# LSH attention before two mixtures of experts: V held stationary over split probabilities, the turned tile handled one tile later, and q and k prepared side by side

## The chip, the core and the metric

The kernel runs on one core of a Trainium2 chip. The metric is the device time of the whole program in microseconds (us); lower is better. The median is taken over several runs.

## The reference

For 2 batches x 8 heads (16 heads), 768 rows and head size 64, attention is masked by locality-sensitive hashing, and its output goes through two expert layers:

```python
q_bits = einsum('bhsd,dk->bhsk', q, proj) > 0      # 6 bits; k_bits alike
mask = q_bucket[:, :, :, None] == k_bucket[:, :, None, :]
scores = where(mask, 0.125 * (q @ k.T), -1e9)
attn = softmax(scores)                             # sum + 1e-9
x = (attn @ v)                                     # to [1536, 512]
x = moe_top2(x); out = moe_top1(x)                 # 8 experts, 512 -> 1024 -> 512
```

## The kernel before

Each engine runs its own queue in order, and waits in it for counts that the others raise. The order of work is written out by hand. H = 16 heads are done one after another (`over_heads`), each as QT = 6 tiles of 128 query rows (j = 0 to 5; n counts tiles over all heads). While head h is computed, the operands of head h+1 are prepared in U = 6 prep units, one a tile.

fp32 values are carried through TensorE's faster fp32r form as a high part (rounded by a copy to fp32r) and a low part (the value minus the high part).

- **Prep** (L1024, L548, L696, L448). SP loads q and k of a head four times in all (each twice, side by side, so that a transpose gives two copies on 64 partitions each). Units 0 to 3 transpose half of k or q (3 transposes); ScalarE copies the high part (`copy_unit`), VectorE subtracts the low part, GpSimd copies q's high part to its other place (`q_copy`). Units 4 and 5 ("bits") multiply by the hash projection in four matmuls, of 128, 64, 128 and 64 contraction rows, and VectorE turns signs into mask operands with two instructions of 12 partitions.
- **Scores** (L1051). Per tile four fp32r matmuls of 384 columns into one of two PSUM pairs.
- **stats** (L720) on VectorE: the row maximum, whether the row has a match, the bias. **expo** (L557) on ScalarE: exp with the row sum.
- **turn** (L1063): six fp32 transposes of the probabilities into `pt_ps`. **evac** (L565, L731): three of four halves are copied to `probsT` by ScalarE, one of four by VectorE.
- **weigh** (L1074): six fp32 matmuls, the turned probabilities stationary, V moving with 64 columns; each appears as two records. Output: 128 rows x 64 into `o_ps`.
- **head_out** (L743): one VectorE instruction a head scales by the inverse row sums into `x_sb`.

TensorE's order per tile is the heart of it:

```python
scores(n, j, h, hp)
prep_unit(h + 1, 1 - hp, j)
weigh(n - 2, ...)          # two tiles late
turn(n - 1, (j - 1) % 2)   # one tile late
```

SP's queue also holds `load_v`, and clears of scratch in HBM (2.5 MB every second head, `clear`, `clear_y`). After attention, routing (L1115) and the expert layers (L1175) follow; their weights are copied and split by ScalarE (`high_part`) and GpSimd (`low_part`) from the moment that ScalarE has left the attention loop.

## Time and profile before

| what | value |
|---|---|
| median of 3 runs | 1034.82 us (1034.65 to 1037.06) |
| profiled execution | 1035.75 us, span of its trace 1033.9 us |
| TensorE matmul busy (PE) | 936.5 us, 91% |
| VectorE busy (DVE) | 587.9 us, 57% |
| ScalarE busy (ACT) | 340.3 us, 33% |
| GpSimd busy (POOL) | 410.1 us, 40% |
| mean DMA rate | 153 GB/s |

The span runs from the first to the last instruction of one profiled execution. Busy shares are means over stages of different kinds: attention until about 348 us, routing, then two expert layers. PEld is the loading of stationary operands, which overlaps matmuls. TensorE's ends are modelled, so spacings between starts tell more than durations.

### The profile page before, as it was taken

What the parts mean: (1) busy time and instruction counts of PE and PEld (TensorE: products, weight loads), DVE (VectorE), ACT (ScalarE), POOL (GpSimd) and SP (SyncE); (2) the same over time, 40 slices, a digit from 0 to 9 for tenths busy, and PEclk for the clock granted to TensorE, in tenths of its full rate; (3) what the DMA queues carried; (4) which work ended last, traced back from release to release, by engine and by line L of the source; (5) the groups of instructions that cost most, each with busy time, mean ns of one, the idle gap of its engine ahead of it and who ended that gap; (6) DMA issues with size and microseconds to landing.
All of it is one profiled execution on the core that took longest, in us unless ns stands there. A gap on an engine that the chain in (4) does not pass through costs nothing. (4 is left out here: it accounts for less than half of the span.)

```text
span 1033.9 us, 19204 instructions
## 1 busy us (share of the span) xinstructions
PE 936.5 (91%) x5502; PEld 793.0 (77%) x5503; DVE 587.9 (57%) x1136; ACT 340.3 (33%) x548; POOL 410.1 (40%) x251
## 2 busy tenths in 40 slices
PE   6999999999999938999999999999854999999980
PEld 4889988988898726888888888888643788888860
DVE  5777777777777474544445544454367454444432
ACT  2655555565555410422121111120212134342000
POOL 1000000000000547966152433331955889896004
PEclk9999999999999967999999999999976999999995
DMA  8351543435514525655252534332765677774107
GB/s 264 95 156 38 147 138 70 139 89 124 142 38 171 203 98 207 238 191 189 75 181 84 170 102 141 122 131 87 231 210 189 216 239 254 234 252 147 47 31 243
DMA packets 116173, 158.31 MB, mean 153 GB/s; under 512 B 57904, under 2 KB 59952, under 8 KB 116144
## 3 DMA queue, kind: packets, MB, share of 16 engines
q1 hardware_dynamic: 83280, 70.37, 22.3%
q10 hardware_dynamic: 26624, 67.12, 19.9%
q0 software_dynamic: 6240, 20.45, 6.1%
q8 instruction: 16, 0.26, 0.1%
q14 instruction: 13, 0.11, 0.0%
HBM read 104.43 MB, written 53.48 MB: 153 GB/s over the span
## 5 line engine op out<-in xcount | busy, mean ns | idle before, releaser
L463 POOL TENSOR_TENSOR wring<-stage,wring 128x1024 f32 (+1 forms) x128 | 302.3, 2395 | 197.1 <-ACT wring L618 197.0
L618 ACT ACTIVATE wring<-stage 128x1024 f32 (+1 forms) x128 | 135.4, 1061 | 429.7 <-POOL wring L463 213.8
L1203 PE MATMUL bank<-wring,xT_hl 128*128 x352 | 142.7, 405 | 5.2 <-DVE xT_hl L936 5.2
L1083 PE MATMUL bank<-raw,work 128*128 128x64 f32 x1152 | 143.6, 275 | 3.2 <-ACT work L569 3.2
L1083 PEld LDWEIGHTS bank<-raw,work 128*128 128x128 f32 x1152 | 135.9, 191 | 12.9 <-issue 10.9
L1220 PE MATMUL bank<-wring,hT_hl 128*128 x352 | 141.6, 402 | 3.2 <-DVE hT_hl L955 3.2
L453 POOL TENSOR_TENSOR wring<-wring,ones 64x384 fp32r<-64x384 f32 x32 | 26.2, 819 | 287.3 <-ACT wring L554 287.3
L1205 PE MATMUL bank<-wring,xT_hl 128*128 x352 | 138.8, 394 | 0.0
L1204 PE MATMUL bank<-wring,xT_hl 128*128 x352 | 137.9, 392 | 0.0
L1222 PE MATMUL bank<-wring,hT_hl 128*128 x352 | 137.8, 391 | 0.0
L1221 PE MATMUL bank<-wring,hT_hl 128*128 x352 | 137.1, 390 | 0.0
L962 DVE COPY work<-bank 128x512 f32<-128x512 f32 x44 | 30.5, 694 | 178.2 <-PE bank L1222 168.5
L561 ACT ACTIVATE work<-bank,stat 128x768 f32<-128x768 f32 x96 | 95.2, 991 | 101.8 <-DVE stat L728 101.8
L722 DVE TENSOR_REDUCE stat<-bank 128x1 f32<-128x768 f32 x96 | 91.8, 956 | 59.7 <-PE bank L1060 58.5
L943 DVE TENSOR_SCALAR work<-bank 128x512 f32<-128x512 f32 x88 | 60.9, 692 | 108.2 <-PE bank L1205 108.2
L1203 PEld LDWEIGHTS bank<-wring,xT_hl 128*128 128x128 f32 x352 | 66.8, 190 | 18.6 <-issue 6.2
L1071 PE MATMUL bank<-ident,work 128*128 128x128 f32 x576 | 79.9, 275 | 0.6 <-ACT work L569 0.6
L1220 PEld LDWEIGHTS bank<-wring,hT_hl 128*128 128x128 f32 x352 | 66.1, 188 | 16.1 <-issue 3.7
L1205 PEld LDWEIGHTS bank<-wring,xT_hl 128*128 128x128 f32 x352 | 66.6, 189 | 14.8
L1222 PEld LDWEIGHTS bank<-wring,hT_hl 128*128 128x128 f32 x352 | 66.1, 188 | 14.7
L1204 PEld LDWEIGHTS bank<-wring,xT_hl 128*128 128x128 f32 x352 | 67.0, 190 | 13.0
L1221 PEld LDWEIGHTS bank<-wring,hT_hl 128*128 128x128 f32 x352 | 66.3, 188 | 12.7
(171 smaller groups left out, 1290.6 us busy)
## 6 DMA issues: line engine op xcount, KB each, us to landing
stage<-in_moe_w_dram ACTq DMA_DIRECT2D x128, 512.0 KB, 4.0
ys<-work SPq DMA_DIRECT2D x44, 256.0 KB, 3.4
work<-xs SPq DMA_DIRECT2D x40, 256.0 KB, 3.5
xs<-stage SPq DMA_DIRECT2D x7, 1024.0 KB, 4.5
ys<-stage SPq DMA_DIRECT2D x7, 1024.0 KB, 8.2
raw<-in_k_dram SPq DMA_DIRECT2D x32, 192.0 KB, 3.6
raw<-in_q_dram SPq DMA_DIRECT2D x32, 192.0 KB, 3.8
xs<-stage SPq DMA_DIRECT2D x7, 512.0 KB, 5.2
```

Source lines behind the costliest of these rows:

```text
L463: nc.gpsimd.tensor_tensor(wring[:, bass.ds(at + DC * F, GW)], stage[:, j % STAGES, :], wring[:, bass.ds(at, GW)].bitcast(F32), ALU.subtrac ...
L561: nc.scalar.activation(probs[par].rearrange("p (b c) -> p b c", b=2), s_ps[par][:, :, 0:HALF], ACT.Exp, bias=stat[:, par, 2:3], scale=stat ...
L618: nc.scalar.activation(wring[:, bass.ds(parity * SLOT + high_at(j), GW)], stage[:, j % STAGES, :], ACT.Copy).then_inc(w_high, 1)
L722: vec.tensor_reduce(stat[:, par, 0:1], s_ps[par][:, :, 0:HALF], AX.XY, ALU.max).then_inc(s_max, 1)
L1071: ins = nc.tensor.transpose(pt_ps[:, half, i * P:(i + 1) * P], probs[par][:, c:c + P], ident[:])
L1083: ins = mm(o_ps[:, j * D:(j + 1) * D], probsT[j % 2][:, i * P:(i + 1) * P], vraw[:, hp, i], start=i == 0, stop=i == QT - 1)
L1203: mm(o, xT_hl[:, 0, c, :], wh, start=c == 0, stop=False)
L1204: mm(o, xT_hl[:, 0, c, :], wl, start=False, stop=False)
L1205: ins = mm(o, xT_hl[:, 1, c, :], wh, start=False, stop=c == DC - 1)
L1220: mm(y_ps[:], hT_hl[:, 0, c, :], wh, start=c == 0, stop=False)
L1221: mm(y_ps[:], hT_hl[:, 0, c, :], wl, start=False, stop=False)
L1222: ins = mm(y_ps[:], hT_hl[:, 1, c, :], wh, start=False, stop=c == FC - 1)
```

## The change

Only the attention stage is edited.

- **Loads and prep.** q and k are loaded once each, side by side in `qk_raw`, so that one transpose turns both. U is 4: two units of three transposes, for both q and k, then two bits units of three matmuls with 128 contraction rows. ScalarE writes high parts to `qk_top` (`top_part`), VectorE low parts to `qk_rest`. Six DMAs on SP's queue (`put_split`), SBUF to SBUF, 64 partitions x 768 columns each, carry them to `q_hl`, `q_hb`, `k_hh`, `k_lb`; one more (`put_bits`, 12 partitions) carries q's half of the bits, which VectorE writes by one instruction instead of two. The next head's scores wait for all seven (`qk_put`). `q_copy` is gone.
- **Probabilities.** `turn` is now two tiles late. ScalarE copies the high part of both halves (`pT_high`), VectorE subtracts the low part in one instruction of 768 columns (`pT_low`). Turning the next tile waits for it (`pt_rdy`).
- **Weighing.** V is split by GpSimd (`split_v`, four instructions of 192 columns a head) with high and low part side by side as a 128-column stationary operand. For each half head (three tiles, 384 columns) twelve fp32r matmuls multiply it by the high and the low part of the turned probabilities, four of them in each tile. The result has on its partitions the sum with V's high part (0 to 63) and with V's low part (64 to 127).
- **Output.** ScalarE copies it to SBUF (`o_copy`), `turn_back` multiplies it as the stationary operand by `fold`, two stacked identities, which turns it back and adds the two halves, and `head_out` scales it, twice a head, three tiles each.
- **stats** negates in the maximum, and its third step is a product of two columns in SBUF.

The diff, cut; its pieces stand in the order layout, SP, GpSimd, ScalarE, VectorE, TensorE. Removed bodies that are in the listing above are left out, as are the start-up and the last tiles, which repeat the same calls.

```diff
--- before.py
+++ after.py
...
 k_lb = [ring_part(3), ring_part(7)]
+qk_top = ring_part(11)
+qk_rest = ring_part(12)
+late = wring[:, SLOT:2 * SLOT]
+TRIO = 3 * P
+pT_top = [late[:, i * QT * TRIO:(i + 1) * QT * TRIO].rearrange("p (c n) -> p c n", n=TRIO) for i in (0, 1)]
+pT_rest = [late[:, i * QT * TRIO:(i + 1) * QT * TRIO].rearrange("p (c n) -> p c n", n=TRIO) for i in (2, 3)]
+v_hl = [late[:, (16 + i) * S:(17 + i) * S].rearrange("p (c x) -> p c x", x=2 * D) for i in range(2)]
+assert 4 * QT * TRIO <= 16 * S and 18 * S <= SLOT and QT == 2 * KH and KH == 3
 probs = [work[:, i * S:(i + 1) * S] for i in range(2)]
-probsT = [work[:, (2 + i) * S:(3 + i) * S] for i in range(2)]
+o_flat = [work[:, 2 * S + i * TRIO:2 * S + (i + 1) * TRIO] for i in range(2)]
+fold = work[:, 3 * S:3 * S + D]
...
+o_ps = banks[3][:, 0, 0:TRIO]
+misc_ps = banks[3][:, 1, :]
...
-PREP = [("k", 0), ("q", 0), ("k", 1), ("q", 1), ("bits", 0), ("bits", 1)]
-U = len(PREP)
...
+U = 4
+PUTS = 7
+S_O0 = 2
...
     def load_qk(h):
-        for raw_rows, t in ((kraw, k), (qraw, q)):
-            for r in range(2):
-                sp.dma_start(raw_rows[:, :, r], head_rows(t, h)).then_inc(qk_ld, 16)
+        for at, t in ((0, q), (D, k)):
+            sp.dma_start(qk_raw[:, :, at:at + D], head_rows(t, h)).then_inc(qk_ld, 16)
...
+    def put(to, at, n, t, row):
+        sp.dma_start(to[at:at + n, :].bitcast(F32), t[row:row + n, :].bitcast(F32)).then_inc(qk_put, 16)
+    def put_split(h, par):
+        sp.wait_ge(prep_ev, h * U + 2)
+        put(q_hl[par], 0, D, qk_top, 0)
+        put(k_hh[par], 0, D, qk_top, D)
+        put(q_hl[par], D, D, qk_rest, 0)
+        put(k_hh[par], D, D, qk_top, D)
+        put(q_hb[par], 0, D, qk_top, 0)
+        put(k_lb[par], 0, D, qk_rest, D)
+    def put_bits(h, par):
+        sp.wait_ge(prep_ev, h * U + 4)
+        put(q_hb[par], D, 2 * BITS, k_lb[par], QB)
...
+    put_split(0, 0)
     load_qk(1)
+    put_bits(0, 0)
...
+    def next_head(h, par):
+        put_split(h + 1, 1 - par)
+        load_qk(h + 2)
+        put_bits(h + 1, 1 - par)
+        sp.wait_ge(v_rdy, h * 2 + 2)
+        load_v(h + 2, par)
     with sp.Fori(0, (H - 2) // 2) as i:
         for par in range(2):
...
+            next_head(i * 2 + par, par)
         for m in range(2):
             clear(m, i * share[m], share[m])
         clear_y(0, i * share[0], share[0])
+    put_split(H - 1, 1)
+    put_bits(H - 1, 1)
...
+    def split_v(h, par, part):
+        c = slice(part % 2 * KH, (part % 2 + 1) * KH)
+        vr = vraw[:, par, c]
+        if part < 2:
+            if part == 0:
+                pool.wait_ge(v_ld[par], (h // 2) * 16 + 16)
+                if not (isinstance(h, int) and h < 2):
+                    pool.wait_ge(s_pv, h * 2 - 2)
+            one = ones[:, 0:KH * D].rearrange("p (c d) -> p c d", d=D) if KH * D <= P else \
+                ones[:, 0:1].unsqueeze(1).broadcast_to([P, KH, D])
+            nc.gpsimd.tensor_tensor(v_hl[par][:, c, 0:D], vr, one, ALU.mult).then_inc(v_top, 1)
+        else:
+            pool.wait_ge(v_top, h * 2 + (part - 1))
+            nc.gpsimd.tensor_tensor(v_hl[par][:, c, D:2 * D], vr, v_hl[par][:, c, 0:D].bitcast(F32),
+                                    ALU.subtract).then_inc(v_rdy, 1)
+    def head(h, hp):
+        for j in range(4):
+            split_v(h, hp, j)
+    over_heads(pool, head)
...
+    def top_part(h, u):
+        act.wait_ge(prep_mm, h * U + (u + 1))
+        nc.scalar.activation(qk_top[:, cols(u)], prep_bank(h, u)[:, 0:HALF], ACT.Copy).then_inc(prep_top, 1)
...
+    def pT_high(n, hh, j):
+        for half in range(2):
+            act.wait_ge(pt_mm, n * 2 + (half + 1))
+            if half == 0 and not (isinstance(hh, int) and hh < 2):
+                act.wait_ge(s_pv, hh - 1)
+            at = j % KH * P
+            nc.scalar.activation(pT_top[j // KH][:, half * KH:(half + 1) * KH, at:at + P],
+                                 pt_ps[:, half, 0:HALF].rearrange("p (c n) -> p c n", n=P),
+                                 ACT.Copy).then_inc(pt_top, 1)
+    def o_copy(hh, par):
+        act.wait_ge(s_pv, hh + 1)
+        nc.scalar.activation(o_flat[par], o_ps, ACT.Copy).then_inc(o_cp, 1)
...
     def head(h, hp):
         for j in range(QT):
             n = h * QT + j
-            if not last(h):
-                copy_unit(h + 1, 1 - hp, j)
+            if j >= 2:
+                pT_high(n - 2, h * 2 + (j - 2) // KH, j - 2)
+            elif not first(h):
+                pT_high(n - 2, h * 2 - 1, QT - 2 + j)
+            if j in (1, 4) and not first(h):
+                o_copy(h * 2 - (2 if j == 1 else 1), 0 if j == 1 else 1)
+            if not last(h) and j < 2:
+                top_part(h + 1, j)
             expo(n, j % 2, j, hp)
-            if j or not first(h):
-                evacs(n - 1, (j - 1) % QT)
     over_heads(act, head)
-    evacs(H * QT - 1, QT - 1)
+    for j in (QT - 2, QT - 1):
+        pT_high((H - 1) * QT + j, 2 * H - 1, j)
+    o_copy(2 * H - 2, 0)
+    o_copy(2 * H - 1, 1)
...
+    link(vec.tensor_tensor(fold, ident[:, 0:D], ident[:, D:P], ALU.add))
+    vec.engine_nop().then_inc(s_o, S_O0)
...
-        what, half = PREP[u]
+        half = u % 2
         c = cols(half)
         bank = prep_bank(h, u)
...
+        if u < 2:
+            dve.wait_ge(prep_top, h * 2 + (u + 1))
+            ins = vec.tensor_tensor(qk_rest[:, c], bank[:, 0:HALF], qk_top[:, c].bitcast(F32), ALU.subtract)
         else:
             dve.wait_ge(prep_mm, h * U + (u + 1))
...
+            b = slice(D, PW)
+            ins = vec.tensor_scalar(k_lb[par][b, c], bank[b, 0:HALF], bit_rule[b, 2:3], bit_rule[b, 3:4],
+                                    ALU.is_gt, ALU.mult)
         ins.then_inc(prep_ev, 1)
...
+        vec.tensor_reduce(stat[:, par, 0:1], s_ps[par][:, :, 0:HALF], AX.XY, ALU.max,
+                          negate=True).then_inc(s_max, 1)
+        dve.wait_ge(s_max, n + 1)
+        vec.tensor_scalar(stat[:, par, 1:2], stat[:, par, 0:1], BIG / 2, SCALE, ALU.is_lt,
+                          ALU.mult).then_inc(s_scale, 1)
+        dve.wait_ge(s_scale, n + 1)
+        vec.tensor_tensor(stat[:, par, 2:3], stat[:, par, 0:1], stat[:, par, 1:2],
+                          ALU.mult).then_inc(s_stat, 1)
+    def pT_low(n, j):
+        dve.wait_ge(pt_top, n * 2 + 2)
+        at = j % KH * P
+        vec.tensor_tensor(pT_rest[j // KH][:, :, at:at + P].rearrange("p (b c) n -> p b c n", b=2),
+                          pt_ps[:, :, 0:HALF].rearrange("p b (c n) -> p b c n", n=P),
+                          pT_top[j // KH][:, :, at:at + P].bitcast(F32).rearrange("p (b c) n -> p b c n", b=2),
+                          ALU.subtract).then_inc(pt_rdy, 1)
...
+    def head_out(h, hp, half):
+        if half == 0:
+            dve.wait_ge(s_rinv, h * 2 + 2)
+        dve.wait_ge(o_back, h * 2 + (half + 1))
         xs = x_sb[:].rearrange("p b t h d -> p (b t) (h d)")
+        to = xs[:, bass.ds(h // HB * QT + half * KH, KH), bass.ds(h % HB * D, D)]
+        vec.tensor_tensor(to, misc_ps[:, 0:KH * D].rearrange("p (t d) -> p t d", d=D),
+                          rinv[:, hp, half * KH:(half + 1) * KH].unsqueeze(2).broadcast_to([P, KH, D]),
+                          ALU.mult).then_inc(s_o, 1)
     def head(h, hp):
         for j in range(QT):
             n = h * QT + j
             stats(n, j % 2)
-            if j == 0 and not first(h):
-                inverse_sums(h - 1, 1 - hp)
-            if not last(h):
+            if j >= 2:
+                pT_low(n - 2, j - 2)
+            elif not first(h):
+                pT_low(n - 2, QT - 2 + j)
+            if not last(h) and j < U:
                 prep_unit(h + 1, 1 - hp, j)
...
+            if not first(h):
+                if j == U - 1:
+                    inverse_sums(h - 1, 1 - hp)
+                if j >= U:
+                    head_out(h - 1, 1 - hp, j - U)
     over_heads(dve, head)
+    for j in (QT - 2, QT - 1):
+        pT_low((H - 1) * QT + j, j)
     inverse_sums(H - 1, (H - 1) % 2)
-    head_out(H - 1, (H - 1) % 2)
+    for half in range(2):
+        head_out(H - 1, (H - 1) % 2, half)
...
-        what, half = PREP[u]
+        half = u % 2
         if not first(h):
-            pe.wait_ge(prep_ev, h * U + u)
+            if u:
+                pe.wait_ge(prep_ev, h * U + u)
+            elif not (isinstance(h, int) and h < 2):
+                pe.wait_ge(s_o, h * 2 - (4 - S_O0))
...
         c = cols(half)
         bank = prep_bank(h, u)
-        to = bank[0:QB + 2 * BITS, 0:HALF]
-        if what in ("k", "q"):
+        if u < 2:
             if u == 0:
-                pe.wait_ge(qk_ld, h * 64 + 64)
-            rows = kraw if what == "k" else qraw
+                pe.wait_ge(qk_ld, h * 32 + 32)
             for i in range(KH):
-                ins = nc.tensor.transpose(bank[:, i * P:(i + 1) * P],
-                                          rows[:, half * KH + i].rearrange("p r d -> p (r d)"), ident[:])
+                ins = nc.tensor.transpose(bank[:, i * P:(i + 1) * P], qk_raw[:, half * KH + i], ident[:])
         else:
...
+            to = bank[0:PW, 0:HALF]
+            mm(to, p_h, qk_top[:, c], start=True, stop=False)
+            mm(to, p_h, qk_rest[:, c], start=False, stop=False)
+            ins = mm(to, p_l, qk_top[:, c], start=False, stop=True)
         ins.then_inc(prep_mm, 1)
     def scores(n, j, h, hp):
         if not (isinstance(n, int) and n < 2):
             pe.wait_ge(s_exp, n - 1)
+        if j == 0:
+            pe.wait_ge(qk_put, h * (16 * PUTS) + 16 * PUTS)
+            pe.wait_ge(prep_ev, h * U + U)
...
     def turn(n, par):
         pe.wait_ge(s_exp, n + 1)
+        if not (isinstance(n, int) and n < 1):
+            pe.wait_ge(pt_rdy, n)
         for half in range(2):
-            if not (isinstance(n, int) and n < 1):
-                pe.wait_ge(pt_b if half else pt_a, n)
             for i in range(KH):
                 c = (half * KH + i) * P
                 ins = nc.tensor.transpose(pt_ps[:, half, i * P:(i + 1) * P], probs[par][:, c:c + P], ident[:])
             ins.then_inc(pt_mm, 1)
...
+    def weigh(hh, b, h, hp, part):
+        if part == 0:
+            pe.wait_ge(v_rdy, h * 2 + 2)
+            pe.wait_ge(pt_rdy, hh * KH + KH)
+            if not (isinstance(hh, int) and hh == 0):
+                pe.wait_ge(o_cp, hh)
+        for i in (2 * part, 2 * part + 1):
+            mm(o_ps, v_hl[hp][:, i], pT_top[b][:, i], start=i == 0, stop=False)
+            ins = mm(o_ps, v_hl[hp][:, i], pT_rest[b][:, i], start=False, stop=i == QT - 1)
+        if part == 2:
+            ins.then_inc(s_pv, 1)
+    def turn_back(hh, b, h):
+        pe.wait_ge(o_cp, hh + 1)
+        if b:
+            pe.wait_ge(s_o, h * 2 + (S_O0 + 1))
+        elif isinstance(h, int) and h >= H - 2:
+            pe.wait_ge(s_o, h * 2 + S_O0)
+        else:
+            pe.wait_ge(prep_ev, h * U + 3 * U)
+        for i in range(KH):
+            ins = mm(misc_ps[:, i * D:(i + 1) * D], o_flat[b][:, i * P:(i + 1) * P], fold, start=True, stop=True)
+        ins.then_inc(o_back, 1)
...
-    pe.wait_ge(dve_c, 20)
-    for u in range(4, U):
...
     def head(h, hp):
         for j in range(QT):
             n = h * QT + j
             scores(n, j, h, hp)
-            if not last(h):
+            if j >= 2:
+                turn(n - 2, j % 2)
+            elif not first(h):
+                turn(n - 2, j % 2)
+            if j == QT - 1:
+                weigh(h * 2, 0, h, hp, 0)
+            elif not first(h):
+                if j < 2:
+                    weigh(h * 2 - 2, 0, h - 1, 1 - hp, j + 1)
+                else:
+                    weigh(h * 2 - 1, 1, h - 1, 1 - hp, j - 2)
+            if not last(h) and j < U:
                 prep_unit(h + 1, 1 - hp, j)
...
+            if not first(h) and j >= U:
+                turn_back(h * 2 - 2 + (j - U), j - U, h - 1)
     over_heads(pe, head)
...
```

## Rows read from the trace of the kernel before

**Rows 1.** Windows: stretch, length, busy PE, PEld, DVE, ACT, POOL, clock, DMA share, GB/s.

```profile
22.00:32.00 10.00, 10.00 (x71) 9.00 (x69) 7.91 (x18) 6.50 (x14) 1.64 (x2) 1.00 0.90 307
...
175.00:225.00 50.00, 49.66 (x370) 44.65 (x371) 37.61 (x81) 28.35 (x59) 3.28 (x4) 1.00 0.37 99
```

**Rows 2.** TensorE's waits, 25 to 330 us: total, times, longest.

```profile
PE bank L1083 <- ACT work L569: 2.7, 15, 0.3
```

**Rows 3.** Timeline of TensorE: start, duration, engine, line, operation.

```profile
204.86 0.42 PE L1059 MATMUL bank<-wring 128*128 128x384 f32 x1
...
205.11 0.34 PE L1060 MATMUL bank<-wring 76*128 76x384 f32 x1
...
205.65 0.49 PE L1039 MATMUL bank<-ident,raw 128*128 128x128 f32 x3
...
205.98 1.45 PE L1083 MATMUL bank<-raw,work 128*128 128x64 f32 x12
...
207.27 0.82 PE L1071 MATMUL bank<-ident,work 128*128 128x128 f32 x6
...
207.85 0.42 PE L1059 MATMUL bank<-wring 128*128 128x384 f32 x1
...
214.24 0.42 PE L1059 MATMUL bank<-wring 128*128 128x384 f32 x1
...
215.29 0.17 PEld L1045 LDWEIGHTS bank<-wring 64*108 64x108 f32 x1 [0.26 <-issue]
...
218.32 0.42 PE L1059 MATMUL bank<-wring 128*128 128x384 f32 x1
...
225.39 0.42 PE L1059 MATMUL bank<-wring 128*128 128x384 f32 x1
```

**Rows 4.** VectorE by line and shape, 25 to 375 us.

```profile
L713 DVE TENSOR_SCALAR wring<-bank,bit_rule 12x384 fp32r<-12x384 f32 x30 | 20.6, 687 | 0.5
...
L791 DVE COPY work<-bank 128x512 f32<-128x512 f32 x12 | 8.2, 691 | 9.4 <-PE bank L1125 9.4
```

**Rows 5.** Timeline of VectorE, ScalarE and GpSimd.

```profile
206.75 0.82 POOL L453 TENSOR_TENSOR wring<-wring,ones 64x384 fp32r<-64x384 f32 x1 [13.33 <-ACT wring L554]
...
207.03 0.55 DVE L728 SCALAR_TENSOR_TENSOR stat<-stat 128x1 f32<-128x1 f32 x1
...
208.21 0.56 DVE L749 TENSOR_TENSOR x_sb<-bank,rinv 128x384 f32 x1
...
208.68 0.55 DVE L735 COPY work<-bank 128x384 f32<-128x384 f32 x1
...
209.15 0.95 DVE L722 TENSOR_REDUCE stat<-bank 128x1 f32<-128x768 f32 x1
...
210.32 0.16 DVE L728 SCALAR_TENSOR_TENSOR stat<-stat 128x1 f32<-128x1 f32 x1
...
210.59 0.99 ACT L561 ACTIVATE work<-bank,stat 128x768 f32<-128x768 f32 x1 [0.94 <-DVE stat L728]
...
211.58 0.86 ACT L569 ACTIVATE work<-bank 128x384 f32<-128x384 f32 x2
```

**Rows 6.** Timeline of SP's queue: DMA issues.

```profile
212.72 1.25 SPq L328 DMA_DIRECT2D raw<-in_k_dram  x2
```

**Rows 7.** DMA view, 186 to 202 us in 40 slices: clears, then head loads.

```profile
GB/s 0 0 0 0 19 108 358 401 410 410 404 404 399 400 404 399 399 405 394 379 353 282 169 241 195 167 282 287 287 244 218 216 218 150 12 0 0 0 0 0
```

**Rows 8.** DMA view, 212 to 219 us in 40 slices: head loads alone.

```profile
GB/s 0 0 0 0 0 0 0 0 0 0 0 18 151 167 240 258 234 151 132 244 260 225 205 252 233 205 237 261 258 268 222 135 64 57 18 3 0 0 0 0
```

**Rows 9.** Timeline at the ends of the attention stage and at the first expert.

```profile
16.95 0.69 PE L1059 MATMUL bank<-wring 128*128 128x384 f32 x1
...
339.52 0.42 PE L1059 MATMUL bank<-wring 128*128 128x384 f32 x1
...
347.07 0.56 DVE L749 TENSOR_TENSOR x_sb<-bank,rinv 128x384 f32<-128x384 f32 x1 [3.25 <-PE bank L1083]
...
396.69 0.79 PE L1203 MATMUL bank<-wring,xT_hl 128*128 x1 [1.77 <-DVE xT_hl L936]
```

More of the change, by code:

```diff
@@ L563, in expo @@
                                      accum_out=rsum[:, hp, j:j + 1]).then_inc(s_exp, 1)
-            def evac(n, par, half, done):
-                act.wait_ge(pt_mm, n * 2 + (half + 1))
-                if not (isinstance(n, int) and n < 2):
-                    act.wait_ge(s_pv, n - 1)
-                nc.scalar.activation(probsT[par][:, cols(half)], pt_ps[:, half, 0:HALF], ACT.Copy).then_inc(done, 1)
-            def evacs(n, j):
-                evac(n, j % 2, 0, pt_a)
-                if j % 2:
-                    evac(n, j % 2, 1, pt_b)
-            for u in range(U):
-                copy_unit(0, 0, u)
+            def pT_high(n, hh, j):
[10 more added lines that the diff above has]
+                nc.scalar.activation(o_flat[par], o_ps, ACT.Copy).then_inc(o_cp, 1)
+            for u in range(2):
+                top_part(0, u)
             def head(h, hp):
@@ L683, in _ @@
             link(vec.tensor_scalar(bit_rule[:, 3:4], second[:], -2.0, 1.0, ALU.mult, ALU.add))
+            link(vec.tensor_copy(bit_rule[QB:P, 2:4], bit_rule[QB:P, 0:2]))
             link(vec.memset(p_f, 0.0))
             dve.wait_ge(proj_ld, 32)
[L687 to L690 removed]
+            for rows, neg, plus in ((slice(0, D), QB, QB + BITS), (slice(D, P), D + BITS, D)):
+                link(vec.tensor_scalar(p_f[rows, neg:neg + BITS], praw[rows, :], -1.0, None, ALU.mult))
+                link(vec.tensor_copy(p_f[rows, plus:plus + BITS], praw[rows, :]))
```

138 lines of the change are left out of this document (29 added, 109 removed).

## The prediction

> **What bounds the kernel now.** I read the stages first. In the attention stage TensorE is busy 49.66 of 50 us, VectorE 37.6, ScalarE 28.4, GpSimd 3.3, and the granted clock is 1.00 [rows 1]. Busy time alone can hide a queue that only waits inside itself, so next I read TensorE's waits: over 305 us it was held for data 2.7 us in all [rows 2]. The timeline gives the order of a tile: scores from 204.86, one prep unit 205.65, weighing 205.98, turning 207.27, next scores 207.85. So scores cost 0.79, three transposes of prep 0.33, the twelve records of a weighing 1.29, six transposes 0.58: 2.99 us. Tiles with a bits unit take 4.08 (214.24 to 218.32). A head takes 225.39 - 204.86 = 20.53 us [rows 3]. TensorE sets it; the other engines wait for it. The stage runs from the first scores at 16.95 to the last result at 347.07 + 0.56 = 347.63; before it, 17 us of loads and set-up; after it, routing and experts, which the edit leaves alone [rows 9].
>
> **TensorE after the change.** Removed per head: six weighings, 6 x 1.29 = 7.7 us, and half of the twelve prep transposes, 0.66. The bits unit falls from 4.08 - 2.99 + 0.33 = 1.42 us to three matmuls. Its old cost per matmul was high because it alternated 64 and 128 contraction rows, and each weight load sat idle 0.26 first [rows 3]; the new three all have 128 rows, as the score matmuls have, whose spacing is (0.79 - 0.25)/3 = 0.18 (the first, after a change of kind, 0.25: 204.86 to 205.11). Three are 0.54, so two units save 1.76. Added: 24 matmuls of 384 columns (the same form as scores), 24 x 0.18 = 4.3, plus 0.07 for each of six changes of kind, 0.4; and six summing matmuls, each two records of the old weighing form (1.29/12 = 0.11), 0.65 per half head. Per head: 6 x (0.79 + 0.58 + 0.79) + 2 x (0.33 + 0.54 + 0.65) = 16.0 us. Bounds: with the weight load as slow as the old bits unit (0.36 a matmul) it would be 20.3; I take 0.18, since operand shapes are those of scores.
>
> **VectorE.** It now subtracts the high part of all six turned tiles. A subtraction from PSUM takes 0.56 for 384 columns, a copy 0.69 for 512; carried on at 1.06 ns a column, 768 columns take 0.96 [rows 4, 5]. An independent instruction starts about 0.09 before the end of the one ahead (208.21 + 0.56 against 208.68 [rows 5]), so count 0.88. Statistics: 209.15 to 210.48 = 1.33, 1.25 to the next start [rows 5]. Six times (1.25 + 0.88) = 12.8; two rest subtractions 0.94; two bits instructions of 0.69 instead of four (1.38); inverse sums 0.32 (two small ones at 0.16); two head_outs of half the size 0.28 each. Sum 16.0 us, against some 15.4 before (37.6/50 of 20.53). So VectorE becomes as long as TensorE. GpSimd's four instructions on V have 192 columns, half of those in the 0.82 row, so 0.41 each; the small statistics instruction with two operands in SBUF went to 0.55 from 0.16 beside a GpSimd instruction [rows 5]. At most 0.8 us a head. I take 0: they start when the last weighing of a head is done, in tiles j=4 and 5, where VectorE has no prep.
>
> **ScalarE.** Six exps at 0.99 and sixteen copies (twelve high parts, two o_copy, two top_part) at 0.43, 0.86 for two [rows 5]: 12.8 us, plus six accumulator reads. Not the bound, but its order matters: copy of the turned tile, then o_copy, then top_part, then exp.
>
> **The loop of one PSUM tile.** pt_ps is single and its next user waits for the subtraction. From the start of a turn to the first ScalarE copy: three transposes, 0.29, and the 0.24 by which the modelled end of the six (0.82) lags their slot of 0.58 [rows 3], 0.5. Then two copies 0.87, a hand-over of 0.11 (210.48 to 210.59 [rows 5]), the subtraction 0.96, a hand-over of 0.15 (an estimate from that one): 2.6 us per tile, 15.5 a head. All three limits (16.0, 16.0, 15.5) are close, so they cannot all be met: each tile takes the longest of its own. With D the start of a tile's statistics on VectorE, the next turn starts at D + 1.25 + 0.96 + 0.15 = D + 2.4.
> j=0: VectorE 1.25 + 0.88 + 0.47 = 2.60, plus 0.15 for the high part, which ScalarE writes only after TensorE's prep: 2.75.
> j=1: o_copy and top_part both stand before exp; the subtraction waits 0.15, the rest subtraction 0.25: 3.0.
> j=2: 1.25 + 0.88 + 0.69 = 2.82, and 0.2 since exp came 0.8 late and the copy behind it: 3.0.
> j=3: 2.82 + 0.32 = 3.15.
> j=4, 5: TensorE, 0.79 + 0.58 + 0.79 + 0.65 = 2.83 each.
> Sum 17.56, say 17.5 us a head, 3.0 less than 20.53.
>
> **The puts.** q and k now reach their places by seven DMAs a head on SP's queue, ahead of load_qk and load_v; scores of the next head wait for all seven. From D of j=0: the second rest subtraction ends at 5.8; six issues at about 0.63 each (1.25 for two loads [rows 6]) last until 9.6. Data follow an issue by about 1.2 (issue 212.72, first bytes in the slice at 213.9, [rows 6, 8]), so they flow from 7.0. Each put moves 192 KB: 0.49 us at the 404 GB/s of the clears [rows 7], 0.9 at the 218 of the head loads [rows 7, 8]. So the six end by 11.3 (issue-bound) to 12.4; load_qk, 0.39 MB at about 220 GB/s, by 13.1 to 14.2; the bits put, issued at 11.7, lands 0.9 behind it (an estimate), by 14.0 to 15.1. The scores want it at 16.3 (start of j=4 at 11.9, then 2.4, turn, weighing and summing). Margin 1.2 to 2.3: hidden, cost nothing. Without that cover every head stalls by the excess. load_v is behind it, with a head to spare. Only at head 1 do the puts stand behind the start-up clears (DMA share 0.90 from 22 to 32 us [rows 1]): I add 2 us there.
> A rule of the Trainium skill speaks against this step. SBUF — State Buffer, Door 1: The DMA port swizzle, says that 64 partitions reach only half of the DMA ports, so such a transfer gets half the bandwidth. By the row of the clears each put is 0.49 us, by the rule 0.97: the six end at 12.8, the bits put lands at 15.5, and the sum stays, with a margin of 0.8; it leans towards rival C. No row here has a 64-partition transfer.
>
> **Ends.** Start: the loads of q and k are two instead of four, 1.3 us earlier [rows 6], but the puts (six issues after the rest subtractions at about 9.2, an estimate, then load_qk, then the bits put at 14.5, landing about 3 later) stand before the first scores: 18.0 against 16.95. Tail: before, last scores start 339.52, result 347.63, 8.1 us [rows 9]. After: statistics and exp 3.6, two full loops for the last two tiles 5.0, twelve matmuls 2.2, o_copy 0.6, summing 0.9, head_out 0.7: 13.0. ScalarE's first expert copy stands behind the last o_copy, 2 us later relative to the result than now; the 49 us of routing until the first expert matmul at 396.69 cover it [rows 9].
>
> **Sum.** Start 18.0; head 0 (no weighing) 15.7; 14 heads x 17.5 = 245; stall 2; five steps in the last head 13.5; tail 13.0: end 307.2 instead of 347.6, that is -40.4. The profiled execution took 1035.75 (span 1033.9 and 1.85 around it), the median is 1034.82, 0.9 lower; from either, -40.4. Predicted median: 994.4 us.
>
> **Rivals.**
> A, perfect overlap: the late exps are absorbed, head 16.0. 15 x 1.5 = 22.5 less: 972. For: queues run ahead of each other; against: three limits within 0.5 us. 0.15.
> B, the hand-over loop dominates: if the two hand-overs of the loop cost 0.28 more each than I read, a tile takes 3.15, a head 18.9; 15 x 1.4 = 21 more: 1015. For: ScalarE's order; against: hand-overs of 0.1 in the rows. 0.15.
> C, the puts are late: slower than before if the stall exceeds 40.4/15 = 2.7 us a head, that is, if the six puts end at 16.3 (13.6 would just do, with 1.8 for load_qk and 0.9 to land behind them): from 7.0, 1.55 us each, some 127 GB/s. At 1.9 us each they end at 18.4, the stall is 4.8 and the time 994 + 72 = 1066. For: no row shows SBUF to SBUF or 64 partitions; against: the slowest row, 256-byte pieces, moves 218 GB/s. 0.10 slower, 0.03 level, 0.03 in between at 1005 to 1030.
> D, TensorE's new matmuls space at 0.36, not 0.18: 20.3 a head, TensorE bound, 994 + 15 x 2.8 = 1036. Against: score rows. 0.01.
> The forecast case, 982 to 1005, has 0.53.
>
> **Numbers.** Reaching to A and B, 968 to 1022 leaves out C's slow part and edges. A measurement of this kernel tells 0.3%, about 3 us, from no change. Faster: 0.53 + 0.15 + 0.15 + 0.03 = 0.86; same 0.04; slower 0.10.
>
> **What would show it.** Head pitch (from one head's first scores to the next) near 17.5; weighing matmuls 0.18 apart; the 768-column subtraction at 0.96; VectorE busy about 92% of the stage; TensorE waiting for VectorE's subtraction in j=0 to 3; puts landing over 1 us before the next head's first scores, with a wait only at head 1. Wrong if TensorE waits for a DMA at each head, or turns wait longer than 0.7 a tile.

## The result, and the profile after

The changed kernel takes 995.76 us (median of 4 runs, 992.95 to 998.51), against 1034.74 (1034.05 to 1037.06) beside it on the same chip: ratio 0.9619, 95% interval 0.9588 to 0.9651, 39 us less. The forecast was 994.4, with 982 to 1005 for its case. The profiled execution took 995.01, span 993.3.

The windows view (columns as in [rows 1]) of the changed kernel, for the stretch of which [rows 1] shows the kernel before:

```profile
175.00:225.00 50.00, 47.02 (x311) 42.54 (x310) 47.41 (x93) 37.90 (x81) 5.96 (x12) 1.00 0.59 152
```

TensorE (first busy figure) fell from 49.66 to 47.02, VectorE (third) rose from 37.61 to 47.41, ScalarE from 28.35 to 37.90. No engine is now busy all the time, and two are at 94 and 95%. The waits view, 40 to 290 us (total, times, longest):

```profile
ACT wring L612 <- PE bank L1123: 32.2, 58, 3.7
ACT work L602 <- DVE stat L772: 21.4, 43, 0.7
PE bank L1123 <- DVE wring L778: 14.1, 31, 0.8
```

L1123 are the transposes of `turn`, L778 is the subtraction in `pT_low`, L612 the copy in `pT_high`, L602 the exp, L772 the last statistics step. TensorE, which waited 2.7 us in all before [rows 2], now waits for VectorE's subtraction: 14.1 us over some 14 heads. Each engine on the loop waits for the one ahead of it.

TensorE's timeline through one head (compare [rows 3]; the six-fold records are one `turn`, the 64-column ones one `turn_back`):

```profile
196.11 0.42 PE L1111 MATMUL bank<-wring 128*128 128x384 f32 x1
...
196.91 0.82 PE L1123 MATMUL bank<-ident,work 128*128 128x128 f32 x6
197.49 0.42 PE L1134 MATMUL bank<-wring 128*128 128x384 f32 x1
197.74 0.34 PE L1135 MATMUL bank<-wring 128*128 128x384 f32 x1
197.92 0.35 PE L1134 MATMUL bank<-wring 128*128 128x384 f32 x1
198.11 0.34 PE L1135 MATMUL bank<-wring 128*128 128x384 f32 x1
198.28 0.49 PE L1094 MATMUL bank<-ident,raw 128*128 128x128 f32 x3
...
203.58 0.34 PE L1097 MATMUL bank<-wring 128*108 128x384 f32 x1
203.75 0.34 PE L1098 MATMUL bank<-wring 128*108 128x384 f32 x1
...
209.26 0.78 PE L1149 MATMUL bank<-work 128*128 128x64 f32 x6
...
211.51 0.85 PE L1123 MATMUL bank<-ident,work 128*128 128x128 f32 x6 [0.70 <-DVE wring L778]
...
213.47 0.42 PE L1111 MATMUL bank<-wring 128*128 128x384 f32 x1
```

First scores to first scores is 213.47 - 196.11 = 17.36 us; it was 20.53 [rows 3]. The weighing (L1134, L1135) and the bits unit (L1097, L1098) step by 0.17 to 0.19, except for the 0.25 behind the first weighing matmul, which follows a change of kind. The longest wait in this head, 0.70, ends when the subtraction does.

VectorE's timeline of the same head: its first maximum, then its longest tile (j = 3) and the one after:

```profile
197.11 0.96 DVE L766 TENSOR_REDUCE stat<-bank 128x1 f32<-128x768 f32 x1 [0.20 <-PE bank L1112]
...
205.49 0.96 DVE L766 TENSOR_REDUCE stat<-bank 128x1 f32<-128x768 f32 x1
...
206.67 0.16 DVE L772 TENSOR_TENSOR stat<-stat 128x1 f32<-128x1 f32 x1
206.78 0.96 DVE L778 TENSOR_TENSOR wring<-bank,wring 128x768 fp32r<-128x768 f32 x1
207.77 0.69 DVE L757 TENSOR_SCALAR wring<-bank,bit_rule 44x384 fp32r<-44x384 f32 x1
208.49 0.17 DVE L785 TENSOR_SCALAR rinv<-rsum 128x6 f32<-128x6 f32 x1
208.69 0.19 DVE L787 RECIPROCAL rinv<-rinv 128x6 f32<-128x6 f32 x1
208.92 0.96 DVE L766 TENSOR_REDUCE stat<-bank 128x1 f32<-128x768 f32 x1
...
210.10 0.40 DVE L772 TENSOR_TENSOR stat<-stat 128x1 f32<-128x1 f32 x1
210.42 0.94 DVE L778 TENSOR_TENSOR wring<-bank,wring 128x768 fp32r<-128x768 f32 x1
```

Tile 3 has no gap: 208.92 - 205.49 = 3.43 us of queued work. In tile 4 the small step L772 takes 0.40 instead of 0.16. GpSimd's timeline shows why; its split of V starts under it:

```profile
209.51 0.97 POOL L492 TENSOR_TENSOR wring<-raw,ones 128x192 fp32r<-128x192 f32 x2 [15.31 <-PE bank L1135]
```

The ends, on TensorE's timeline: first scores of head 0, of head 1, of the last head, its last tile, and the first expert matmul (compare [rows 9]):

```profile
19.37 0.69 PE L1111 MATMUL bank<-wring 128*128 128x384 f32 x1 [7.33 <-DMA wring<-wring]
...
38.20 0.44 PE L1111 MATMUL bank<-wring 128*128 128x384 f32 x1 [2.59 <-DMA wring<-wring]
...
283.04 0.42 PE L1111 MATMUL bank<-wring 128*128 128x384 f32 x1
...
296.05 0.42 PE L1111 MATMUL bank<-wring 128*128 128x384 f32 x1
...
358.35 0.79 PE L1280 MATMUL bank<-wring,xT_hl 128*128 x1 [1.77 <-DVE xT_hl L990]
```

The two waits in brackets are for the puts. After head 1 no head waits for them. The last `head_out` ends at 308.98, where the kernel before had 347.63 [rows 9].

### The profile page after: what moved, and what is told of

The parts are those of the page before. It is cut to its first block and busy times, and to the rows that moved or that the text cites. A ratio compares the mean times of both kernels' runs of the same rounds, so it can differ in the third digit from the quotient of the medians.

```text
span 993.3 us, 17923 instructions
## 1 busy us (share of the span) xinstructions
PE 871.6 (88%) x4798; PEld 739.3 (74%) x4799; DVE 604.2 (61%) x1136; ACT 357.9 (36%) x596; POOL 416.5 (42%) x283
## 5 line engine op out<-in xcount | busy, mean ns | idle before, releaser
L492 POOL TENSOR_TENSOR wring<-raw,ones 128x192 fp32r<-128x192 f32 x32 | 15.6, 507 | 244.9 <-PE bank L1135 241.7
L602 ACT ACTIVATE work<-bank,stat 128x768 f32<-128x768 f32 x96 | 95.3, 993 | 23.3 <-DVE stat L772 22.6
L766 DVE TENSOR_REDUCE stat<-bank 128x1 f32<-128x768 f32 x96 | 91.4, 952 | 15.7 <-PE bank L1112 14.7
L1123 PE MATMUL bank<-ident,work 128*128 128x128 f32 x576 | 82.1, 279 | 19.9 <-DVE wring L778 18.1
L612 ACT ACTIVATE wring<-bank 128x384 fp32r<-128x384 f32 x192 | 84.1, 492 | 38.7 <-PE bank L1123 38.5
L778 DVE TENSOR_TENSOR wring<-bank,wring 128x768 fp32r<-128x768 f32 x96 | 91.7, 956 | 6.8 <-ACT wring L612 5.3
L1123 PEld LDWEIGHTS bank<-ident,work 128*128 128x128 f32 x576 | 64.1, 142 | 41.6 <-issue 39.4
L1111 PE MATMUL bank<-wring 128*128 128x384 f32 x192 | 71.9, 375 | 9.9 <-DMA wring<-wring 9.9
L1280 PEld LDWEIGHTS bank<-wring,xT_hl 128*128 128x128 f32 x352 | 66.7, 189 | 18.7 <-issue 6.3
L1297 PEld LDWEIGHTS bank<-wring,hT_hl 128*128 128x128 f32 x352 | 66.2, 188 | 16.1 <-issue 3.7
L1282 PEld LDWEIGHTS bank<-wring,xT_hl 128*128 128x128 f32 x352 | 66.6, 189 | 14.3
L1299 PEld LDWEIGHTS bank<-wring,hT_hl 128*128 128x128 f32 x352 | 66.1, 188 | 14.3
```

The lines of the kernel that those rows point to most:

```text
L602: nc.scalar.activation(probs[par].rearrange("p (b c) -> p b c", b=2), s_ps[par][:, :, 0:HALF], ACT.Exp, bias=stat[:, par, 2:3], scale=stat ...
L766: vec.tensor_reduce(stat[:, par, 0:1], s_ps[par][:, :, 0:HALF], AX.XY, ALU.max, negate=True).then_inc(s_max, 1)
L778: vec.tensor_tensor(pT_rest[j // KH][:, :, at:at + P].rearrange("p (b c) n -> p b c n", b=2), pt_ps[:, :, 0:HALF].rearrange("p b (c n) -> ...
L1123: ins = nc.tensor.transpose(pt_ps[:, half, i * P:(i + 1) * P], probs[par][:, c:c + P], ident[:])
L1280: mm(o, xT_hl[:, 0, c, :], wh, start=c == 0, stop=False)
L1282: ins = mm(o, xT_hl[:, 1, c, :], wh, start=False, stop=c == DC - 1)
```

## The experiments

Every ratio is against the kernel before, on the same chip; every edit is one to the changed kernel. "Head" is the steady distance between first scores. Only puts12 has no steady one.

| run | median us | ratio, 95% interval | head us |
|---|---|---|---|
| again | 994.38 | 0.9623 (0.9596 to 0.9651) | 17.37 |
| pe_less | 996.52 | 0.9620 (0.9596 to 0.9645) | 17.22 |
| dve_less | 975.61 | 0.9430 (0.9409 to 0.9451) | 16.05 |
| puts12 | 1078.25 | 1.0409 (1.0383 to 1.0436) | 22.2 to 24.1 |
| turn_one | 1045.27 | 1.0115 (1.0093 to 1.0138) | 21.24 |
| turn_one_b | 1005.81 | 0.9718 (0.9700 to 0.9736) | 18.33 |
| stat_ptr | 993.55 | 0.9606 (0.9582 to 0.9630) | 17.19 |
| out_act | 996.07 | 0.9630 (0.9606 to 0.9655) | 17.41 |
| start | 990.28 | 0.9587 (0.9564 to 0.9610) | 17.37 |
| best | 988.33 | 0.9543 (0.9528 to 0.9558) | 17.20 |
| best_inv | 989.46 | 0.9555 (0.9541 to 0.9570) | 17.17 |

**again**: the changed kernel as it is, for the size of a difference that means nothing.

> The changed kernel once more, beside the runs that vary it. Head pitch 17.4 us (first scores of a head to first scores of the next), first scores at 19.4, head 1 held 2.6 us by the puts, time 993 to 998 us.

994.38, against 995.76 in the first comparison: 1.4 us between two medians of one kernel.

### Which engine bounds a head

**pe_less** takes work from TensorE alone. It leaves out the products with the low parts of the probabilities:

```diff
-  mm(o_ps, v_hl[hp][:, i], pT_top[b][:, i], start=i == 0, stop=False)
-  ins = mm(o_ps, v_hl[hp][:, i], pT_rest[b][:, i], start=False, stop=i == QT - 1)
+  ins = mm(o_ps, v_hl[hp][:, i], pT_top[b][:, i], start=i == 0, stop=i == QT - 1)
```

> Leaves out the twelve weighing matmuls a half head that use the low part of the probabilities' pT_rest (six of twelve), so 12 x 0.175 = 2.1 us of TensorE a head. Theory: VectorE sets the head (busy 16.5 of 17.4 us), so the head loses at most the 0.9 that VectorE idles: 0 to 13 us less than the changed kernel. Rival, TensorE sets the head: 15 x 2.1 = 32 us less. Rival, the hand-over loop of the one PSUM tile sets it: no change.

**dve_less** takes work from VectorE alone. `pT_low` subtracts only the first half of the columns, and the products of the second half read the same low parts, so those of their own are left out:

```diff
-  vec.tensor_tensor(pT_rest[...][:, :, at:at + P]..., pt_ps[:, :, 0:HALF]..., ...)
+  vec.tensor_tensor(pT_rest[...][:, 0:KH, at:at + P], pt_ps[:, 0, 0:HALF]..., ...)
...
-  ins = mm(o_ps, v_hl[hp][:, i], pT_rest[b][:, i], ...)
+  ins = mm(o_ps, v_hl[hp][:, i], pT_rest[b][:, i % KH], ...)
```

> pT_low subtracts only the first 384 of 768 columns (the other low parts are left out, the matmuls use the first ones again), so VectorE does 6 x 0.40 = 2.4 us less a head, TensorE the same. Theory: the head falls until TensorE's 16.0 us of work holds it, 1.3 us a head, 20 us less than the changed kernel. Rival, TensorE sets it already: under 5 us less. Rival, the hand-over loop: 2.4 a head, 36 us less.

The windows view of 175 to 225 us, pe_less:

```profile
175.00:225.00 50.00, 41.85 (x280) 36.91 (x281) 47.69 (x94) 38.83 (x83) 4.63 (x9) 1.00 0.59 154
```

and dve_less:

```profile
175.00:225.00 50.00, 49.09 (x339) 46.95 (x338) 44.51 (x101) 40.63 (x89) 6.22 (x12) 1.00 0.78 215
```

In pe_less TensorE is idle 8 us of 50 and VectorE is as busy as ever; the head is only 0.15 shorter (17.22) and the time does not move. In dve_less VectorE has 2.9 us less, TensorE goes to 49.09, and 19 to 20 us are gone: the head of 16.05 is the forecast's TensorE sum of 16.0. So VectorE holds the head, and TensorE stands 1.3 us behind it. The edit of dve_less also makes the loop of the one PSUM tile 0.40 us shorter, so by itself it doesn't tell VectorE's full queue from that loop.

The timeline of the changed kernel does. From the first maximum of a head (197.11) to the end of the subtraction in tile 4 (210.42 + 0.94 = 211.36) VectorE shows no wait: 14.25 us. From there the chain runs over TensorE: 0.15 of hand-over, then turn, weighing, turn-back and the first scores of the next head (211.51 to 213.47, 1.96 us), and 1.00 later the next head's first maximum (214.47). 14.25 + 0.15 + 1.96 + 1.00 = 17.36, the whole head. In tile 5 VectorE waits. So what leaves VectorE ahead of the subtraction in tile 4 counts in full, what it does behind that does not, and of TensorE's work only that last stretch counts. pe_less fits: two matmuls less there are 0.35 us, but the small statistics step beside GpSimd took 0.60 in its trace instead of 0.40, the queue grew by 0.20, and 0.15 is left.

### Is the order of the loop what costs?

**turn_one** turns a tile one tile after its scores, not two, and puts the transposes at the end of TensorE's tile; `pT_high` and `pT_low` move with it.

```diff
   scores(n, j, h, hp)
-  if j >= 2 or not first(h): turn(n - 2, j % 2)
   weigh(...)
   prep_unit(...)
   turn_back(...)
+  if j or not first(h): turn(n - 1, (j - 1) % 2)
```

> Undoes the word later: each tile is turned, copied and subtracted one tile after its scores again, not two; TensorE's order in a tile is scores, weighing, prep, summing, turn. Theory: VectorE's queue sets the head and has the same instructions, so the head pitch stays at 17.4 us within 0.5, and the end is one tile shorter, about 2.5 us less than the changed kernel. Rival: with exp of the tile before only just done, each turn waits for it; 0.5 us or more a tile, 45 us more than the changed kernel.

1045.27, slower than the kernel before by 1.2% (1.0115). My theory fell; the rival had the size. But its reason is not what TensorE's timeline shows:

```profile
212.17 0.34 PE L1135 MATMUL bank<-wring 128*128 128x384 f32 x1
213.27 0.55 PE L1094 MATMUL bank<-ident,raw 128*128 128x128 f32 x3 [0.76 <-DVE wring L753]
213.65 0.60 PE L1123 MATMUL bank<-ident,work 128*128 128x128 f32 x4
```

The transposes (L1123) do not wait for exp. They stand behind a prep unit (L1094) that waits for VectorE's previous prep unit (L753), which VectorE does after `pT_low`, which needs the transposes before. The edit had closed a second loop. In other tiles a bits unit or a turn-back waits for VectorE in the same place.

**turn_one_b** takes that one thing out: scores, weighing, turn, then prep and turn-back.

```diff
   weigh(...)
+  if j or not first(h): turn(n - 1, (j - 1) % 2)
   prep_unit(...)
   turn_back(...)
-  if j or not first(h): turn(n - 1, (j - 1) % 2)
```

> The transposes of a tile come one tile after its scores, as in turn_one, but now TensorE's order is scores, weighing, transposes, prep, turn-back, so that the prep units no longer stand ahead of the transposes. If what slowed turn_one (21.24 us a head) was the prep units' wait for VectorE standing ahead of the transposes, the head falls to 17.3 to 18.3 us and the kernel to 993 to 1008. If the exponentials' latency is what a distance of two tiles hides, the head stays at 20 us or more and the time at 1030 or above, and the rows show TensorE's transposes waiting for ScalarE's exp rather than for VectorE. Between the two, 18.3 to 20, both count.

1005.81, a head of 203.32 - 184.99 = 18.33 us. The head stands at the upper end of the 17.3 to 18.3 expected, the time inside 993 to 1008. Of the 3.87 us that turn_one lost per head, 2.91 were the place of the prep units and turn-backs ahead of the transposes. The other 0.96 is what the second tile of distance hides; turn_one_b also has the weighing ahead of the turn, but the transposes still wait for exp behind it. TensorE's timeline and its waits, 40 to 290 us, now name exp (L602):

```profile
202.02 0.87 PE L1123 MATMUL bank<-ident,work 128*128 128x128 f32 x6 [0.59 <-ACT work L602]
```

```profile
PEld bank L1123 <- ACT work L602: 39.0, 54, 0.9
```

### The puts, rival C

**puts12** issues six more puts a head, to places that nothing reads; the scores wait for all thirteen.

```diff
   put(k_lb[par], 0, D, qk_rest, D)
+  for i in range(6):
+      put(ring_part(13 + i), i % 2 * D, D, qk_top, 0)
```

> Six more puts a head of the same size into unused columns, ahead of load_qk and the bits put. Theory: the puts have a margin of about 1.6 us a head; six more issues take 3.8 us on the queue, so the bits put lands 2.2 us or so later than its slot allows: 0.5 to 2.5 us a head, 8 to 35 us more. Rival, the puts are far from mattering: no change. Rival, they already cost each head: 3.8 us a head or more, 57 us or more.

1078.25: 83.9 us over again, far more than the theory's 8 to 35. The number is in the reach of the second rival (57 or more), but not by its reason: in the unedited kernel no head after head 1 waits for the puts. TensorE's timeline at the first scores of a head, then the windows view for the wait's aftermath and a stretch without one:

```profile
211.25 0.68 PE L1113 MATMUL bank<-wring 128*128 128x384 f32 x1 [3.61 <-DMA wring<-wring]
211.72 0.52 PE L1114 MATMUL bank<-wring 76*128 76x384 f32 x1
212.04 0.52 PE L1113 MATMUL bank<-wring 128*128 128x384 f32 x1
```

```profile
211.20:214.00 2.80, 2.75 (x11) 2.66 (x12) 1.04 (x2) 0.35 (x1) 0.00 (x0) 0.50 1.05 407
214.00:220.00 6.00, 6.00 (x30) 5.49 (x30) 4.12 (x9) 4.01 (x10) 0.00 (x0) 0.70 0.55 210
220.00:231.00 11.00, 10.09 (x67) 9.21 (x68) 10.43 (x22) 8.08 (x18) 2.07 (x4) 1.00 0.87 204
```

This head takes 234.85 - 211.25 = 23.6 us, 6.2 over 17.4. Of that 3.3 is the wait at its end. The rest, some 2.9, goes with the clock: after the wait the granted clock is 0.50 (1.2 GHz), matmuls step by 0.32 instead of 0.18, and it is 0.70 in the mean of the next 6 us. The other heads bear this out. All wait 3.3 to 4.0, but in the next one, from 234.85, the clock is back sooner (0.96 in the mean of 237.65 to 243.6), and it takes 22.3. From 71.63 to 347.49 a head takes 22.2 to 24.1 us, 23.0 in the mean, 5.6 over 17.4; 15 times that is 84.

The put's price is in the DMA view of 200 to 224 us (40 slices of 0.6; the puts and the loads behind them flow until 211):

```profile
DMA  8999999999999999999999999999500000009999
GB/s 230 292 241 220 210 220 205 246 241 241 236 246 204 194 210 240 201 279 401 416 399 420 393 413 403 406 403 406 212 0 0 0 0 0 0 0 220 256 271 215
```

With all DMA engines busy the first 17 slices move 194 to 292 GB/s, 228 in the mean; the zero fills behind them move 400. The slices hold puts and, at their end, the head loads; at that rate a put of 192 KB takes 0.86 us (an estimate). Six more are 5.2 us, the wait is 3.3 to 3.6, so the unedited kernel has a margin of 1.6 to 1.9. Its own trace agrees: the bytes of puts and loads, load_v included, flow until about 211.7, and the scores that need them start at 213.47 without a wait.

### The small steps, and the ends

**stat_ptr** gives the third statistics step its factor as a pointer scalar, so that it has one tensor operand in SBUF instead of two.

```diff
-  vec.tensor_tensor(stat[:, par, 2:3], stat[:, par, 0:1], stat[:, par, 1:2], ALU.mult)
+  vec.tensor_scalar(stat[:, par, 2:3], stat[:, par, 0:1], stat[:, par, 1:2], None, ALU.mult)
```

> The third statistics step takes the scale as a per-partition scalar instead of as a second tensor in SBUF. Theory: once a head that step takes 0.40 instead of 0.16 us beside GpSimd's instructions on V; with VectorE full, 0.24 us a head come back, 3 to 4 us less than the changed kernel. Rival: the scalar operand collides too, or that time was idle: no change.

VectorE by line, 40 to 290 us, this kernel, and below it the changed kernel:

```profile
L772 DVE TENSOR_SCALAR stat<-stat 128x1 f32<-128x1 f32 x87 | 18.6, 214 | 3.1
```

```profile
L772 DVE TENSOR_TENSOR stat<-stat 128x1 f32<-128x1 f32 x87 | 17.3, 199 | 3.0
```

The mean is longer (214 ns against 199), but it is 212 to 216 every time, where the other form is 160 or, beside GpSimd, 400 to 460. The head is 17.19 instead of 17.37 in the traces, 2.5 us over 14 heads; the median is 0.8 to 2.2 below the two of the changed kernel, which themselves stand 1.4 apart. The head is the evidence here, not the median.

**out_act** moves `head_out` from VectorE to ScalarE (three copies of 64 columns with a scale for each half).

```diff
-  vec.tensor_tensor(to, misc_ps[:, 0:KH * D]..., rinv[...].broadcast_to([P, KH, D]), ALU.mult)
+  for i in range(KH):
+      ins = nc.scalar.activation(to_i, misc_ps[:, i * D:(i + 1) * D], ACT.Copy, scale=rinv[...])
```

> head_out moves from VectorE to ScalarE, three instructions of 64 columns per half head. Theory: VectorE sets the head, so its two instructions of 0.28 us leave the head: 0.5 us a head, 6 to 9 us less than the changed kernel. Rival: they stand in tiles j=4 and 5, where summing on TensorE and the order on ScalarE hold the tile, and ScalarE's six instructions of some 0.2 us delay exp: no change or more.

The windows view of 175 to 225 us:

```profile
175.00:225.00 50.00, 47.00 (x312) 42.64 (x311) 45.55 (x87) 40.83 (x99) 6.06 (x12) 1.00 0.59 152
```

VectorE has 1.9 us less in 50 (0.65 a head) and the head is 17.41. The time, 996.07, does not move: the rival was right. `head_out` stands behind the subtraction of tile 4, off the chain above; VectorE just waits longer there, 0.49 for ScalarE's copies in tile 5. The same engine paid for work taken from ahead of that point, in dve_less and stat_ptr. ScalarE's copies start 0.13 later behind the three new instructions, which is a small loss on the other side.

**start** changes what happens before head 2: the start's zero fills go behind the attention, the bit rows are put ahead of the next load, and GpSimd's first split waits for VectorE's first prep units.

```diff
   put_split(0, 0)
-  load_qk(1)
   put_bits(0, 0)
+  load_qk(1)
-  (three kinds of clears)
...
   put_bits(H - 1, 1)
+  (the same clears)
...
+  if first(h): pool.wait_ge(prep_ev, 4)
   pool.wait_ge(v_ld[par], ...)
```

> The start-up clears move to the end of the attention loop, the first bits put ahead of the second head's loads, and GpSimd's first split of V waits until the first prep is done. Theory: first scores at about 16 instead of 19.4 us, and no wait of 2.6 us for the puts at head 1: 5 to 6 us less than the changed kernel. Rival: the clears only move their price to the end, where ScalarE waits for them before the first expert copy: no change or more.

990.28, 4.1 to 5.5 us under the two medians of the changed kernel, at the lower edge of the 5 to 6 expected. VectorE's timeline in the start, changed kernel:

```profile
6.36 0.51 DVE L740 TENSOR_SCALAR work<-praw 64x6 f32<-64x6 f32 x1
6.90 0.43 DVE L741 COPY work<-praw 64x6 f32<-64x6 f32 x1
7.37 0.56 DVE L742 CAST wring<-work 128x108 fp32r<-128x108 f32 x1
```

and start:

```profile
6.36 0.17 DVE L742 TENSOR_SCALAR work<-praw 64x6 f32<-64x6 f32 x1
6.57 0.17 DVE L743 COPY work<-praw 64x6 f32<-64x6 f32 x1
6.77 0.22 DVE L744 CAST wring<-work 128x108 fp32r<-128x108 f32 x1
```

VectorE's constants, slowed beside GpSimd, are 1.4 us sooner, so the puts are issued at 8.74 instead of 10.16. Even so, the first scores come at 18.41, only 0.96 sooner and not at the 16 expected, with a wait of 7.78 for the puts: the DMA engines are busy with loads there. The wait at head 1 is gone. From the first scores to those of head 2 it is 51.42 - 18.41 = 33.0 us, against 57.11 - 19.37 = 37.7 (36.2 in again). The rival, a price at the end, does not show: from the last `head_out` to the first expert matmul it is 49.1 us, as in the kernel before.

**best** is start and stat_ptr together; **best_inv** also moves the inverse sums from tile 3 to tile 4.

> start and stat_ptr together: zero fills of the start moved behind the attention, the bit rows put before the next load, GpSimd's first V split behind the first prep units, and the third statistics step with its factor as a pointer scalar. If their gains add (8.5 us at the start from the traces, 0.18 us times 15 heads = 2.6), 984.5 to 988.5 with a head of 17.2 us. If the stat step's gain is only freed time that VectorE then waits away, 990, as start alone.

> best, with the two small steps of the inverse sums moved from tile j = 3 (the longest turn on VectorE, 3.43 us between two maxima) to tile j = 4 (2.63 us, where the loop holds VectorE). If tile 4 has slack, 0.2 to 0.3 us a head less: 980 to 985. If VectorE's queue is as good as full in every tile, the work moves and nothing is gained: within 1 us of best. The steps stand ahead of pT_low there, so a loss of up to 0.3 us a head (990) is possible if the loop through pT_low is what bounds tile 4.

988.33 (987.26 to 989.61, 5 runs) and 989.46 (986.64 to 990.39). The first is just inside the 984.5 to 988.5 expected. But the expectation's 8.5 us for the start is not in the traces; head 2 begins 57.11 - 51.42 = 5.7 sooner in start. best is 6.1 to 7.4 us under the changed kernel's two medians, and its interval (0.9528 to 0.9558) meets neither that of the changed kernel (0.9588 to 0.9651) nor that of start (0.9564 to 0.9610): the parts add, as far as these intervals tell. Moving the inverse sums changes the head by 0.03 us. They stand ahead of the subtraction of tile 4 in both kernels, and so on the same stretch of full queue: tile 3 gets 0.43 shorter between two maxima, tile 4 0.39 longer. No run put them behind that subtraction, where VectorE has time.

## Why the prediction was right, point by point

The mechanism held: VectorE and TensorE within reach of each other, VectorE's subtraction the wait that remains, the puts hidden. That 994.4 and 995.76 are 1.4 us apart is partly luck, since the terms are off by more, in both directions.

| term | forecast | measured |
|---|---|---|
| first scores | 18.0 | 19.37 |
| head 0 and the stall | 15.7 + 2 | 38.20 - 19.37 = 18.8, with a wait of 2.59 |
| heads 1 to 14 | 14 x 17.5 = 245 | 283.04 - 38.20 = 244.8 |
| five steps of the last head | 13.5 | 296.05 - 283.04 = 13.0 |
| tail | 13.0 | 308.98 - 296.05 = 12.9 |
| end of the stage | 307.2 | 308.98 |
| from there to the end of the span | 686.3, as before | 684.3 |

**TensorE after the change.** The sum of 16.0 us and the 0.18 for a matmul held: dve_less, where TensorE is busy 49.09 of 50, has a head of 16.05. The sum was high by some 0.3: three prep transposes take 0.25 (198.28 to 198.53) instead of 0.33, six summing matmuls 0.58 instead of 0.65. Rival D (0.36 a matmul) is out by the timeline of the changed kernel.

**VectorE.** Mis-sized by 0.5 us a head in busy time (47.41/50 of 17.36 is 16.5, not 16.0), and by 0.8 as the forecast counted, from start to start: tiles 0 to 4, which have no wait, take 14.4 (197.11 to 211.55), tile 5 some 2.4 without its waits (an estimate from the spacings of tile 4), 16.8 in all. The terms in the rows: statistics 206.78 - 205.49 = 1.29 instead of 1.25, six times; the subtraction ahead of a bits instruction 0.99 instead of 0.88, twice; inverse sums 0.43 instead of 0.32; and the collision with GpSimd, which I had placed in tiles 4 and 5 and then set to 0: 0.24 once a head, found there.

**The loop of one PSUM tile.** 2.6 us forecast. Where nothing else is in the way, in the last head, TensorE's timeline has two turns 2.57 apart:

```profile
291.52 0.85 PE L1123 MATMUL bank<-ident,work 128*128 128x128 f32 x6 [0.31 <-DVE wring L778]
...
294.09 0.85 PE L1123 MATMUL bank<-ident,work 128*128 128x128 f32 x6 [0.33 <-DVE wring L778]
```

Rival B, hand-overs 0.28 longer each, is out. Between two maxima the tiles take 2.70, 2.69, 2.99, 3.43, 2.63 and 2.92, against 2.75, 3.0, 3.0, 3.15, 2.83 and 2.83. The sum of 17.36 against 17.56 is nearer than its parts: tile 1 was too long by 0.31, and tile 3 too short by 0.28, VectorE's mis-sized terms. That the sum came out is luck in part. I had charged tiles 0, 1 and 2 some 0.7 us for VectorE waiting for late copies (0.15, 0.4, 0.2); in the trace it does not wait there. What fills that time is VectorE's own work, which I had 0.8 too short. TensorE's waits for the subtraction, which I expected in tiles 0 to 3, are longest in tiles 4 and 5 (0.23 and 0.70). Rival A, a head of 16.0 by full overlap, asked for limits that stand apart; dve_less moved VectorE's away and reached it.

**The puts.** I set them between 0.49 and 0.9 us each, data until 11.3 to 12.4 after the maxima of tile 0, margin 1.2 to 2.3. puts12 gives 0.86 (an estimate, with the head loads in it) and a margin of 1.6 to 1.9. The rule in the Trainium skill, SBUF — State Buffer, Door 1: The DMA port swizzle, would have made it 0.97, an estimate. The run lies near that and far from the 0.49 by the clears; but puts and clears differ in more than their partitions, and no run here varied those alone. Rival C was right about the mechanism and cheap in its price: it counted the wait and not the clock after it. For 3.5 us of wait in 14 or 15 heads it would have said 49 to 53; 84 was measured. The point from which the puts decide lies at a shorter wait than the 2.7 us a head that I gave: at head 1 of the changed kernel a wait of 2.59 costs 4.1 with the slow clock behind it. In again, the same kernel, the wait there was 2.17, the granted clock stayed at 1.00 and the head took 17.39, so a wait does not always bring the clock down.

**Ends.** The start was 1.4 us too short in the forecast: the bits put was issued at 15.29 instead of 14.5, and the scores came 4.1 behind it instead of some 3.5. start shows VectorE's constants slowed by GpSimd (1.4 us) and full DMA engines as its two parts, but putting the first right gave only 0.96 (and the first scores of best and best_inv, with the same start, came at 17.89 and 18.84, so this is about the scatter). Of the 7.8 us of wait that stay, how much is the loads' share is open. The stall of 2 us was 2.59, and head 1 takes 57.11 - 38.20 = 18.9 instead of 17.4, with a granted clock (the figure behind the busy times) of 0.60 in its first 2.8 us:

```profile
38.20:41.00 2.80, 2.80 (x12) 2.71 (x13) 1.27 (x3) 0.78 (x2) 0.00 (x0) 0.60 0.03 6
```

That 1.5 us was not in the sum; inside "14 x 17.5" it was paid by a steady head of 17.38.

**Beyond the stage.** 2.0 us less than before, after a routing stretch of 49.4 (358.35 - 308.98) against 49.1. This is within the scatter of the runs (5 us), and I give it no cause.
